# One batch's attention in plain fp32: products, copies and output of the first four head pairs in a kernel of attention and two MLPs

**Profiler page.** One profiled execution on the slowest core, in us unless ns is written; L12 is line 12 of the kernel. 1 busy time (PEld: TensorE's weight loads), 2 busy tenths in 40 slices (PEclk: granted clock), 3 DMA queues, 4 the chain that ended last, 5 costly groups with the idle time before them and its releaser, 6 DMA issues.

```text
span 1153.3 us, 19627 instructions
## 1 busy us (share of the span) xinstructions
PE 1084.1 (94%) x6180; PEld 996.5 (86%) x6180; DVE 797.2 (69%) x1514; ACT 651.4 (56%) x1396; POOL 736.4 (64%) x774
## 2 busy tenths in 40 slices
PE   5886999999899899899689999999999999999998
PEld 4665999998699788788579999999879999999986
DVE  6877548556667786677859874788796876388742
ACT  4875556546466575765545553555645564365632
POOL 3664768568366776576758866388663877548731
PEclk9985999999999999999989999999999999999999
DMA  6633445354354544422232223022232222202211
GB/s 157 166 99 80 123 132 153 104 138 137 110 142 121 133 134 107 136 66 73 74 100 73 75 74 95 16 74 74 88 95 75 73 74 92 73 21 72 74 55 55
DMA packets 184070, 109.97 MB, mean 95 GB/s; under 512 B 64864, under 2 KB 163168, under 8 KB 183968
## 3 DMA queue, kind: packets, MB, share of 16 engines
q1 hardware_dynamic: 181536, 108.12, 32.9%
q10 hardware_dynamic: 2432, 0.59, 0.2%
HBM read 103.88 MB, written 4.79 MB: 94 GB/s over the span
## 4 chain that ended last, share of the span: by engine, by line
PE 44%; DVE 5%; issue 2%; ACT 1%; POOL 1%; DMA 0%; ACTq 0%; DVEq 0%; SPq 0%; POOLq 0%
PE psum L1645 29%; PE psum L1489 15%; DVE u_sp L1008 1%; DVE x_t L1140 1%; DVE b_sp L1016 1%; DVE a_sp L1187 0%; DVE x_t L1031 0%; DVE sq_sum L1087 0%; DMA out<-u_gate_val 0%; ACT wo_sp L1267 0%; DVE u_gate_val L1216 0%; ACT u_sp L1278 0%; PE psum L1566 0%; POOL s L967 0%; ACT th L1449 0%
## 5 line engine op out<-in xcount | busy, mean ns | idle before, releaser
L1645 PE MATMUL psum<-b_sp,a_sp 128*128 128x384 f32 x2016 | 353.1, 335 | 2.6 <-ACT p L1421 1.3
L1645 PEld LDWEIGHTS psum<-b_sp,a_sp 128*128 128x128 f32 x2016 | 348.9, 188 | 6.3 <-issue 3.5
L1605 PE MATMUL psum<-xs,gv_sp 128*128 128x384 f32 x1152 | 237.5, 348 | 0.4 <-POOL gv_sp L886 0.4
L1605 PEld LDWEIGHTS psum<-xs,gv_sp 128*128 128x128 f32 x1152 | 194.2, 188 | 8.6 <-issue 4.3
L893 POOL TENSOR_TENSOR wo_sp<-raw,wo_sp 128x512 fp32r<-128x512 f32 x96 | 135.2, 1412 | 103.7 <-ACT wo_sp L1267 103.7
L1008 DVE TENSOR_TENSOR u_sp<-u_raw,u_sp 128x384 fp32r<-128x384 f32 (+1 forms) x96 | 128.9, 1345 | 83.2 <-ACT u_sp L1278 82.4
L1489 PE MATMUL psum<-wo_sp,u_sp 128*128 128x512 f32 x648 | 160.7, 407 | 16.8 <-POOL wo_sp L893 8.3
L1489 PEld LDWEIGHTS psum<-wo_sp,u_sp 128*128 128x128 f32 x648 | 123.7, 193 | 51.0 <-DVE u_sp L1008 11.2
L886 POOL TENSOR_TENSOR gv_sp<-raw,gv_sp 128x1024 fp32r<-128x1024 f32 x48 | 116.2, 2420 | 75.6 <-ACT gv_sp L1260 74.5
L1489 PE MATMUL psum<-u_sp,wo_sp 128*128 128x384 f32 x864 | 162.1, 343 | 0.5 <-DVE u_raw L1117 0.3
L1489 PEld LDWEIGHTS psum<-u_sp,wo_sp 128*128 128x128 f32 x864 | 151.0, 189 | 3.2 <-issue 1.4
(11 more groups left out here) (118 smaller groups left out, 1679.4 us busy)
## 6 DMA issues: line engine op xcount, KB each, us to landing
raw<-in_moe_w_gate SPq DMA_DIRECT2D x96, 256.0 KB, 3.0
raw<-in_moe_w_val SPq DMA_DIRECT2D x96, 256.0 KB, 3.4
raw<-in_moe_w_out SPq DMA_DIRECT2D x96, 256.0 KB, 2.9
cum_bc<-cum_scratch SPq DMA_DIRECT2D x32, 288.0 KB, 4.4
cum_tail<-cum_scratch SPq DMA_DIRECT2D x32, 144.0 KB, 3.6
v_raw<-in_v SPq DMA_DIRECT2D x32, 128.0 KB, 2.4
q_raw<-in_q SPq DMA_DIRECT2D x30, 128.0 KB, 2.6
k_raw<-in_k SPq DMA_DIRECT2D x30, 128.0 KB, 2.4
```

What stands on the lines that cost most here:

```text
L1605: mm = nc.tensor.matmul(psum[:, bank, 0:W], w_sp[:, w, int(g), kt, :], x_sp[:, x, kt, c * W:(c + 1) * W], start=kt == 0 and (w, x) == PASS ...
L1645: mm = nc.tensor.matmul(psum[:, bank, 0:W], a_sp[n % GV_RING][:, w, A_PLACE[a_name], kt, :], b_sp[:, x, B_PLACE[b_name], kt, :], start=fre ...
```

**Old kernel.**

| what | value |
|---|---|
| median of 3 runs | 1154.22 us |
| the profiled execution | 1155.13 us, span 1153.3 us |
| mean granted TensorE clock | 0.979 of full |
| TensorE busy | 1084.1 us (94%) |
| VectorE busy | 797.2 us (69%) |
| GpSimd busy | 736.4 us (64%) |
| ScalarE busy | 651.4 us (56%) |

**Task.**

```python
def _attn_ref(q, k, v, s):              # 4 batches, 8 heads, 576 tokens, 64 wide, fp32
    scores = scale * np.matmul(q, k.transpose(0, 1, 3, 2))
    cum = np.cumsum(np.maximum(s, 0.0), axis=-1)
    bias = -(cum[:, :, :, None] - cum[:, :, None, :])
    scores = np.where(causal, -1e9, scores + np.minimum(bias, 0.0))
    scores = scores - np.max(scores, axis=-1, keepdims=True)
    attn = np.exp(scores)
    attn = attn / (np.sum(attn, axis=-1, keepdims=True) + 1e-09)
    return np.matmul(attn, v)
# x (2304 x 512) then goes through two gated MLPs (512 to 1536 to 512), the first after an RMS norm:
#   silu(x @ w_gate) * (x @ w_val) @ w_out
```

**Modification.** For the first four pairs (`PLAIN = 4`) Q, K, P and V are kept in one fp32 copy, and the products are plain fp32 matmuls. VectorE alone copies Q, K and O out of PSUM, ScalarE alone the transposed P. V goes into the product as loaded, through two buffers, up to two pairs ahead. Both heads of O are written to one bank, on two halves of its partitions, and copied together, so that PV1 is one step in place of two. The other pairs are as before.

```diff
+    PLAIN = BATCH_PAIRS
...
             if turns and i2 == 1:
                 yield "PV1", p2, 0, 0
-                yield "PV1", p2, 1, 0
+                if p2 >= PLAIN:
+                    yield "PV1", p2, 1, 0
             if n >= LAG + TILES and i2 == FULL:
                 yield "PV0", p2 - 1, 0, 0
-                if turns:
+                if turns and p2 >= PLAIN:
...
+    ring_by = ["ACT" if x[0] == "T" and x[1] < PLAIN else "DVE" if x[0] != "R2" and x[1] < PLAIN else "both" for x in ring_use]
+    ring_hi_no = [sum(x == "both" for x in ring_by[:n + 1]) for n in range(len(ring_by))]
+    ring_done_no = [sum(x != "ACT" for x in ring_by[:n + 1]) for n in range(len(ring_by))]
+    pt_no = [sum(x == "ACT" for x in ring_by[:n + 1]) for n in range(len(ring_by))]
+    RINGS = ring_done_no[-1]
...
+                pt_f = sb(plain, "pt_f", [P, 2, PT_LEN])
+                k_f = [sb(plain, f"k_f{i}", [P, S]) for i in range(2)]
+                q_f = [sb(plain, f"q_f{i}", [P, FULL * P]) for i in range(2)]
+                q_tail_f = [sb(plain, f"q_tail_f{i}", [P, P]) for i in range(2)]
+                v_f = [sb(plain, f"v_f{i}", [P, 2, TILES, D]) for i in range(2)]
...
+        def ring_taken(eng, n):
+
+            if ring_by[n] == "ACT":
+                eng.wait_ge(pt_copied, pt_no[n])
+            else:
+                eng.wait_ge(ring_done, ring_done_no[n])
...
-            sp.wait_ge(zeroed, 1)
-            load_v(0)
+            sp.wait_ge(zeroed, 3)
+            for p in range(2):
+                load_v(p)
...
+                elif kind == "PV0" and a + 2 < PLAIN:
+                    sp.wait_ge(ring_ready, ring_use[kind, a, b, c] + 1)
+                    load_v(a + 2)
+                elif kind == "PV0" and a + 2 == PLAIN:
+                    load_v(PLAIN)
...
+                if kind == "Q" and a < PLAIN:
+                    n = ring_use[kind, a, b, c]
+                    if b == 0 and a >= 2:
+                        dve.wait_ge(s_ready, unit(a - 2, 0) + 1)
+                    dve.wait_ge(ring_ready, n + 1)
+                    apart(dve)
+                    for src, dst in plain_copies(a, b, ring_bank[n]):
+                        x = nc.vector.tensor_copy(dst, src)
+                    x.then_inc(ring_done, 1)
+                elif kind == "T" and a < PLAIN:
+                    pass
+                elif kind in ("PV0", "PV1") and a < PLAIN:
+                    n = ring_use[kind, a, b, c]
+                    tok, toks = (0, Q0) if kind == "PV0" else (Q0, Q1)
+                    dve.wait_ge(ring_ready, n + 1)
+                    apart(dve)
+                    nc.vector.tensor_copy(x_t[:, a, tok:tok + toks], psum[:, ring_bank[n], 0:toks]).then_inc(ring_done, 1)
...
+                if kind in ("Q", "PV0", "PV1") and a < PLAIN:
+                    pass
+                elif kind == "T" and a < PLAIN:
+                    n = ring_use[kind, a, b, c]
+                    src, dst = t_views(b, c, ring_bank[n], (pt_f,))
+                    act.wait_ge(ring_ready, n + 1)
+                    nc.scalar.activation(dst, src, ACT.Copy).then_inc(pt_copied, 1)
...
+                    if b < FULL and a < PLAIN:
+                        w, qs = width(b), slice(b * P, (b + 1) * P)
+                        for hh in range(2):
+                            part = slice(hh * D, hh * D + D)
+                            mm = nc.tensor.matmul(psum[:, s_banks[n][hh], 0:w], q_f[par][part, qs], k_f[par][part, 0:w],
+                                                  start=True, stop=True)
+                    elif a < PLAIN:
+                        for x in range(2):
+                            mm = nc.tensor.matmul(psum[:, s_banks[n][x], 0:HALF], q_tail_f[par][:, :],
+                                                  k_f[par][:, x * HALF:x * HALF + HALF], start=True, stop=True)
...
+                elif kind == "PV0" and a < PLAIN:
+                    ring_taken(pe, ring_use["T", a, 0, 1])
+                    apart(pe)
+                    for kb in range(2):
+                        p0 = (PT_C0, PT_C1)[kb]
+                        for hh in range(2):
+                            mm = nc.tensor.matmul(psum[hh * D:hh * D + D, bank, kb * P:Q0], v_f[a % 2][:, hh, kb, :],
+                                                  pt_f[:, hh, p0:p0 + Q0 - kb * P], start=kb == 0, stop=kb == 1)
+                    mm.then_inc(ring_ready, 1)
+                elif kind == "PV1" and a < PLAIN:
+                    ring_taken(pe, ring_use["T", a, 2, 1])
+                    pe.wait_ge(v_f_loaded[a % 2], (a // 2 + 1) * 64)
+                    apart(pe)
+                    for kb in range(TILES):
+                        c0 = max(kb * P - Q0, 0)
+                        for hh in range(2):
+                            mm = nc.tensor.matmul(psum[hh * D:hh * D + D, bank, c0:Q1], v_f[a % 2][:, hh, kb, :],
+                                                  pt_f[:, hh, kb * Q1 + c0:(kb + 1) * Q1], start=kb == 0, stop=kb == TILES - 1)
+                    mm.then_inc(ring_ready, 1)
```

More of the change, by code:

```diff
@@ L81, in attention_order @@
             yield "Q", 0, u, 0
-        yield "V", 0, 0, 0
         yield "M", 0, FULL, 0
@@ L288, in attention_moe_program @@
             ring_held[bank] = n
-            if x[0] in ("PV0", "PV1"):
+            if x[0] in ("PV0", "PV1") and x[1] >= PLAIN:
                 o_before[x] = o_last
                 o_last = n
-    RINGS = len(ring_bank)
+    ring_by = ["ACT" if x[0] == "T" and x[1] < PLAIN else "DVE" if x[0] != "R2" and x[1] < PLAIN else "both" for x in ring_use]
[3 more added lines that the diff above has]
+    RINGS = ring_done_no[-1]
     s_banks, s_before, s_held = [], [], {}
@@ L436, in attention_moe_program @@
             gv_sp = [sb(one, f"gv_sp{i}", [P, 2, 2, KT, P], F32R) for i in range(GV_RING)]
+            plain = ExitStack()
+            with plain:
+                pt_f = sb(plain, "pt_f", [P, 2, PT_LEN])
[3 more added lines that the diff above has]
+                v_f = [sb(plain, f"v_f{i}", [P, 2, TILES, D]) for i in range(2)]
             xs1 = sb(one, "xs1", [P, 2, KT, W], F32R)
@@ L461, in attention_moe_program @@
         OUT_ROWS = 3
-        s_in, cum, zeros = (u_flat[0:HEADS, n * S:(n + 1) * S] for n in range(3))
+        s_in, cum, zeros = (sq_sum[0:HEADS, n * S:(n + 1) * S] for n in range(3))
         def raw_tiles(kind, n):
@@ L502, in attention_moe_program @@
         ring_done = sem("ring_done")
+        pt_copied = sem("pt_copied")
+        v_f_loaded = [sem(f"v_f_loaded{i}") for i in range(2)]
         sq_made = sem("sq_made")
@@ L573, in t_blocks, with t_views @@
             return (1, 0) if i == 1 else range(i + 1)
-        def t_views(i, x, bank):
+        def t_views(i, x, bank, places):
             if i < FULL:
@@ L579, in t_views, with plain_copies @@
                     src = src.rearrange("p (k c) -> p k c", c=P)
-                return src, pt_tile(pt_hi, x, i), pt_tile(pt_lo, x, i)
+                return [src] + [pt_tile(pt, x, i) for pt in places]
             k0, k1 = T_TAIL[x]
             src = psum[:, bank, 0:(k1 - k0) * P].rearrange("p (k h c) -> p k h c", h=2, c=TAIL)
-            return src, pt_tails(pt_hi, k0, k1), pt_tails(pt_lo, k0, k1)
+            return [src] + [pt_tails(pt, k0, k1) for pt in places]
+        def plain_copies(p, u, bank):
+            par = p % 2
+            if u < 2:
+                return [(psum[:, bank, 0:FULL * P], (q_f, k_f)[u][par][:, 0:FULL * P])]
+            got = []
+            for hh in range(2):
+                part, cols = slice(hh * D, hh * D + D), slice(hh * TAIL, hh * TAIL + TAIL)
+                got.append((psum[part, bank, 0:TAIL], q_tail_f[par][part, cols]))
+            got.append((psum[:, bank, TAIL:2 * TAIL], k_f[par][:, FULL * P:S]))
+            return got
         def qkt_copies(p, u, bank):
@@ L733, in bank_free @@
                 else:
-                    eng.wait_ge(ring_done, ring_held[bank] + 1)
+                    ring_taken(eng, ring_held[bank])
                 if bank == rms_bank(0, 0):
@@ L772, in load_v @@
             def load_v(p):
+                dst, loaded = (v_f[p % 2], v_f_loaded[p % 2]) if p < PLAIN else (v_raw, v_loaded)
                 for hh in range(2):
                     n = p * 2 + hh
-                    sp.dma_start(v_raw[:, hh, 0:FULL, :], vf[n, 0:FULL * P, :].rearrange("(t r) d -> r t d", r=P)
-                                 ).then_inc(v_loaded, 16)
-                    sp.dma_start(v_raw[0:TAIL, hh, FULL, :], vf[n, FULL * P:S, :]).then_inc(v_loaded, 16)
+                    sp.dma_start(dst[:, hh, 0:FULL, :], vf[n, 0:FULL * P, :].rearrange("(t r) d -> r t d", r=P)
+                                 ).then_inc(loaded, 16)
+                    sp.dma_start(dst[0:TAIL, hh, FULL, :], vf[n, FULL * P:S, :]).then_inc(loaded, 16)
             def load_cum(p):
@@ L833, in _ @@
                     next_raw("gv", 0)
+                elif kind == "PV0" and a + 2 < PLAIN:
```

(71 more changed lines are left out.)

**Estimate beforehand.** The prediction took in-order VectorE to bound the first four pairs, then TensorE at likeliest 15 us per pair. Four pairs at about 1.2 us less plus 1 us of clock gave 1154.2 - 6 = 1148 us, range 1140 to 1160.

**After the run.** The kernel now needs 0.81% less time.

The change makes the kernel faster by 0.8%: 1146.52 us (median of 20 runs, 1141.41 to 1153.10) against 1156.49 us (20 runs of the kernel before on the same chips), a ratio of 0.9919 with a 95% interval of 0.9906 to 0.9932, that is 9.4 us. The profiled execution after took 1150.06 us (span 1148.3), in the upper part of its runs, at a mean granted clock of 0.978.

The account below looks back on a forecast made before the run.

Parts of the forecast that it names:

- In-order VectorE bounds the pair: First four pairs, before the change: VectorE busy 14.2 us of a 16.15 us pair and the bound, TensorE close behind at 13.7.
- The way of O: O out of PSUM, per pair: half of VectorE's O additions (0.9 us) removed, and ScalarE's o_tmp copies among about 3.7 us.
- TensorE gets 1.8 us per pair more: Plain Q K and P V, per pair: about 8.2 us with heads overlapping in half, against some 6.4 before; TensorE becomes the bound.
- heads that overlap by half: Assumed for plain Q K and P V: about 8.2 us per pair, against 10.5 if the two heads never overlap.
- 1.67 ns a column: Price put on a plain fp32 column on TensorE, with 3,136 columns per pair for Q K and 3,200 for P V.
- The sum: Over the first four pairs: about 1.2 us less each, plus 1 us of clock, 6 us in all.
- The path to the other side: Heads' plain products run one after another, TensorE needs 18 us per pair, four pairs cost 8 us more: 1162 us; slower 0.18.
- The clock: From 70 to 90 us, where 0.73 was granted, a busier TensorE may hold its clock, giving back 1 to 2 us.

**Why the prediction was right in the time, and wrong in the cause.**

The forecast was 1148 us, faster by 6; measured were 1146.5 us, faster by 9.4 in the ratio. That it came near is luck: the terms of its sum were not those that the runs showed.

**The main cause.** The gain lies in the plain P V and in the way its result O leaves PSUM: in one VectorE copy for both heads of a pair, in place of a chain from ScalarE's copy to VectorE's addition, head by head, in two queues that work in order. With all other work of ScalarE, VectorE and GpSimd put back for the four pairs (the splits of Q, K and V, the subtractions of P), but P V plain and O on its new way, the kernel took 1149.1 us against 1156.4 before: 7.2 of the 9.4 us. With only O's copies put back on ScalarE and VectorE in turn, it took 1152.2: six us lost, part of them by a lower granted clock.

How the 7.2 us divide between O's way and the shorter P V matmuls is not shown: no run has O's new way with the split P V, and the stand-in for O's old way was heavier than the original. There are two estimates. P V got shorter by 0.49 us in PV1 (2.71 to 2.22, start to start) and 0.17 in PV0 (0.97 to 0.80), 2.6 us over four pairs, and 6.7 us more of TensorE work cost 5.2 when it was added, so about 2 us are TensorE's, which leaves about 5 for O's way. The waits give less: in the kernel before, from 20 to 100 us, TensorE waited 2.2 us and ScalarE 3.2 us for O's additions, and the copies of the next P stood behind ScalarE's wait; with the stand-in both waited 5.0 us and six were lost, so the original's waits would be worth 2.7 to 3.9. After the change neither waits for them. O's way is thus likely the largest part, at some 3 to 5 us; what the clock, V's earlier loads and PV1 as one step hold of the rest stays open.

**"In-order VectorE bounds the pair" was wrong.** The step took the busiest engine of the stretch (VectorE, 17.58 of 20 us) for the bound. With its ten subtractions per pair put back, and the banks of P waiting for them, VectorE was busy 36.3 of 40.8 us and the kernel took 1146.25 us, the same as without them. A queue that is 89% full can still be done in time each time; a chain that crossed two queues twice counted for more. That TensorE would become the bound came closer: in the changed kernel it is busy 11.76 us of a pair of 13.46 (46.45 to 59.91 us).

**The way of O was mis-sized.** The prediction had it as busy time: 0.9 us of VectorE and the o_tmp copies of ScalarE, in a sum that went by TensorE. It was a wait, worth some 3 to 5 us by the estimates above.

**"TensorE gets 1.8 us per pair more" was wrong.** It rested on heads that overlap by half. In PV1 they overlap almost wholly: both heads took 2.27 us, and 3.94 when they were put one after another. In Q K they overlap in part: S of 384 columns for two heads takes 0.85 us from start to start (59.06 to 59.91), where the prediction's 1.67 ns a column makes 1.28 us without overlap. S became a little longer (384 columns: 0.79 to 0.92 us), P V shorter, so that TensorE's work hardly changed and a pair went to 13.45 us, not 15. The sum had a slip of its own here: 13.7 us of TensorE and 1.8 more are 15.5, which leaves 2.6 us for four pairs and not 4.8; and the 16.15 us of a pair that it started from held about 0.9 us of half clock. The path to the other side was priced in the right direction: with the heads of P V apart the kernel took 1151.5 us, which is 5.2 us lost by the ratio, yet not the whole gain. The Trainium skill says in TensorEngine Tiling (Array Packing), section Tiling Modes, that different tiles of the array can run matmuls in parallel; 2.27 against 3.94 us agrees.

**The clock** was a term of 1 us. In the profiled executions TensorE ran PV1 of the last plain pair at half clock before (1.43 us for five passes, 1.2 GHz; 5.31 us in all, where PV1 took 2.71 at full clock) and at full clock after, which makes 2.6 us of the 7.6 that the first MLP starts earlier. The changed kernel in turn ran S ahead of PV1 of the second pair at half clock (1.65 us in place of 0.92). The clock differs from run to run of one kernel: the 20 runs after were granted 0.975 to 0.987 on average and took 1141.4 to 1153.1 us. At an equal average of 0.985 the kernel before took 1152.8 to 1154.6 us (three runs), the changed one 1143.7 to 1146.6 (five): the gain is there without a difference in average clock. The medians, 0.981 before (34 runs beside the experiments) and 0.985 after, leave the clock a share that these runs don't isolate.

**What to carry to other kernels.**

Before an engine's busy share is taken for the bound, look for chains in which a tile passes from one in-order queue to another and back: what stands behind the wait in the first queue pays, and neither queue has to be full. Draining a PSUM bank by one engine in one instruction over all 128 partitions was worth more here, by estimate some 3 to 5 us, than relieving the busiest engine of its subtractions, which showed no gain. Where a product has a stationary side of 64 columns, alternate the two halves of the array from matmul to matmul: the order alone made PV1, of five matmuls to a head, 2.27 us or 3.94; in PV0, of two to a head, it made no difference (0.87 and 0.88).

**What the runs showed of the hardware.**

A tiny VectorE instruction can last until a GpSimd one that began before it has ended. rden, 128x2 elements, has a median of 0.16 us; in the changed kernel one of them ended with GpSimd's subtraction (79.83 + 2.38 = 82.21 us, 80.24 + 2.00 = 82.24 us):

```profile
79.83 2.38 POOL L927 TENSOR_TENSOR gv_sp<-raw,gv_sp 128x1024 fp32r<-128x1024 f32 x1 [1.72 <-ACT gv_sp L1323]
...
80.24 2.00 DVE L1143 TENSOR_SCALAR rden<-den 128x2 f32<-128x2 f32 x1
```

In the kernel before the same two ended together too (88.40 and 88.42 us):

```profile
86.03 2.37 POOL L886 TENSOR_TENSOR gv_sp<-raw,gv_sp 128x1024 fp32r<-128x1024 f32 x1 [1.06 <-ACT gv_sp L1260]
...
86.73 1.69 DVE L1080 TENSOR_SCALAR rden<-den 128x2 f32<-128x2 f32 x1
```

It lies inside a wait of TensorE, 4.36 us after the change and 4.05 before. The Trainium skill, SBUF — State Buffer, section SBUF: two separate sides, says that GpSimd and VectorE share a pair of ports which, against a VectorE instruction in a two-port mode, the one that starts first holds for its whole length; the two pairs of ends agree with that, and no run here shows which mode rden ran in.

A plain fp32 matmul of 384 columns shows as two records and takes 0.88 us with its drain at full clock, 1.62 us at half.
